# q and k loaded in 32 by 32 strips and transposed by VectorE instead of TensorE

### What does this kernel compute?

```python
B, H, S, D = 4, 8, 576, 64                      # attention, window 64
scores = q @ k.transpose(0, 1, 3, 2) / sqrt(D)
scores = where((rel >= 0) & (rel < 64), scores, -1e9)      # rel = query position - key position
attn = softmax(scores) @ v
x = attn.transpose(0, 2, 1, 3).reshape(2304, 512)
h = x @ w_in                                     # 512 x 2048
x = (h - tanh(h)) @ w_out                        # 2048 x 512
# second stage: cosine routing, top 1 of 8 experts, tokens grouped by expert
out[mask] = gate * (relu(x[mask] @ w1[e]) @ w2[e])         # w1 512 x 1024, w2 1024 x 512
```

### Which lines change?

For the woven groups (groups 8 to 47, units 4 to 23) q and k are loaded differently. Tokens modulo 32 go to 32 partitions, and each head's 64 columns are cut into two strips of 32 columns that go to different quarters of the partitions. A transpose of every 32 by 32 block then puts the columns on the partitions and the tokens along the row, the layout that the scores need. VectorE does it from the loaded tile straight into the q and k tiles, so these groups have no TensorE transposes and no copy from PSUM. A unit is loaded with 8 issues for each of its one or two parts in place of 4, in runs of 32 elements (128 bytes) in place of 64 (256 bytes). The load of a later unit into the same buffer waits for VectorE's transposes in place of TensorE's. The factor 1/8 of the scores moves from the copy of q to the instruction that masks and takes the maximum (its multiplier) in all groups.

```diff
--- before.py
+++ after.py
@@ -272,7 +272,7 @@
 
 
         def psT(g):
-            return grouped((5, 0)[g % 2] if g < FIRST else 5)
+            return grouped((5, 0)[g % 2])
 
         def psS(g):
             return grouped((1, 2)[g % 2] if g < FIRST else 5)
@@ -324,7 +324,7 @@
             return (one, 0, GB), (two, GB, 2 * GB)
 
         def loads_of_qk(u):
-            return 4 * len(parts(u))
+            return 8 * len(parts(u))
 
         def loads_of_v(u):
             return sum(3 if w % GP == 0 else 2 for w, _, _ in parts(u))
@@ -393,6 +393,20 @@
             for h in range(2):
                 at = (H * (w // GP) + 2 * (u % PAIRS) + h) * NB + GB * (w % GP)
                 eng.dma_start(to[:, start:end, h, :], blocks[:, at:at + end - start, :]).then_inc(loaded, 16)
+
+        def strips(u):
+            return qk[buffer_of(u)][:].rearrange("p b h d -> p (b h d)").rearrange("p (x b c d) -> p x b c d", x=2, b=2 * GB, c=2)
+
+        def load_strips(eng, u, loaded):
+
+            for x, rows_of in enumerate((q, k)):
+                for h in range(2):
+                    for half in range(2):
+                        at = 32 * (2 * h + half)
+                        for w, start, end in parts(u):
+                            first_row = (H * (w // GP) + 2 * (u % PAIRS) + h) * S + GT * (w % GP)
+                            strip = bass.AP(rows_of.tensor, first_row * D + 32 * half, [[D, 32], [32 * D, 2 * (end - start)], [1, 32]])
+                            eng.dma_start(strips(u)[at:at + 32, x, start:end, :, :].rearrange("p b c d -> p (b c) d"), strip).then_inc(loaded, 16)
 
         def load_q(eng, u, part, loaded):
             load_blocks(eng, q_blocks, qk[buffer_of(u)][0:WINDOW], u, part, loaded)
@@ -418,10 +432,11 @@
         @block.sync
         def _(sp):
             def load_qk_unit(u):
-                wait(sp, qk_transposed, 2 * u - 2 if u >= PAIRS + 2 else 2 * u - 6)
-                for part in parts(u):
-                    load_q(sp, u, part, qk_loaded[u % 2])
-                    load_k(sp, u, part, qk_loaded[u % 2])
+                if u >= PAIRS + 2:
+                    sp.wait_ge(qk_evacuated, 2 * u - 2)
+                else:
+                    sp.wait_ge(qk_transposed, 2 * u - 6)
+                load_strips(sp, u, qk_loaded[u % 2])
 
             def load_v_unit(u):
                 wait(sp, attended, 2 * u - 2 if u >= PAIRS + 2 else 2 * u - 6)
@@ -924,25 +939,34 @@
             carries = [0]
 
             def evacuate(g):
-                i, hp = g % 2, pair_of(g)
-                dve.wait_ge(qk_transposed, g + 1)
+                i, hp, u, a = g % 2, pair_of(g), g // 2, g % 2
+                if g < FIRST:
+                    dve.wait_ge(qk_transposed, g + 1)
+                elif a == 0:
+                    dve.wait_ge(qk_loaded[u % 2], 16 * sum(loads_of_qk(before) for before in earlier(u)))
 
                 wait(dve, scored, g - 1)
                 for h in range(2):
                     rows = slice(h * D, (h + 1) * D)
-                    dve.tensor_scalar(qbd[i][rows, :, h, :], psT(g)[rows, :, 0:WINDOW], float(D) ** -0.5, None, ALU.mult)
+                    if g < FIRST:
+                        dve.tensor_copy(qbd[i][rows, :, h, :], psT(g)[rows, :, 0:WINDOW])
+                    else:
+                        dve.transpose(qbd[i][rows, :, h, :], strips(u)[rows, 0, GB * a:GB * a + GB, :, :].rearrange("p b c d -> p b (c d)"))
                 wait(dve, scored, g if g % 2 else g - FIRST + 2)
                 if window_of(g) % GP:
                     carries[0] += 1
                     dve.tensor_copy(kT[hp][:, 0, :], kT[hp][:, GB, :]).then_inc(carried, 1)
                     dve.wait_ge(carried, carries[0])
-                dve.tensor_copy(kT[hp][:, 1:1 + GB, :], psT(g)[:, :, WINDOW:P]).then_inc(qk_evacuated, 1)
+                if g < FIRST:
+                    dve.tensor_copy(kT[hp][:, 1:1 + GB, :], psT(g)[:, :, WINDOW:P]).then_inc(qk_evacuated, 1)
+                else:
+                    dve.transpose(kT[hp][:, 1:1 + GB, :], strips(u)[:, 1, GB * a:GB * a + GB, :, :].rearrange("p b c d -> p b (c d)")).then_inc(qk_evacuated, 1)
 
             def mask_max(g, units):
 
                 for u in units:
                     last = dve.tensor_tensor_reduce(sm[g % 4][:, u, :], psS(g)[:, u, :], (mask0 if window_of(g) % GP == 0 and u == 0 else mask)[:],
-                                                    -1.0, -2.0 * MASKED, ALU.add, ALU.min, nmx[:, g % 4, u:u + 1])
+                                                    -float(D) ** -0.5, -2.0 * MASKED, ALU.add, ALU.min, nmx[:, g % 4, u:u + 1])
                 if units[-1] == GB - 1:
                     last.then_inc(maxed, 1)
 
@@ -1311,14 +1335,9 @@
                 u, a = g // 2, g % 2
                 if g == 0:
                     pe.wait_ge(first_qk_loaded[PAIRS], 64)
-                elif g < FIRST:
+                else:
                     pe.wait_ge(first_qk_loaded[u], 64)
-                elif a == 0:
-                    pe.wait_ge(qk_loaded[u % 2], 16 * sum(loads_of_qk(before) for before in earlier(u)))
-                if g < FIRST:
-                    wait(pe, qk_evacuated, g - 1)
-                else:
-                    pe.wait_ge(maxed, g)
+                wait(pe, qk_evacuated, g - 1)
                 for v in range(GB):
                     last = pe.transpose(psT(g)[:, v, :], qk[buffer_of(u)][:, GB * a + v, :, :].rearrange("p h d -> p (h d)"), ident[:])
                 last.then_inc(qk_transposed, 1)
@@ -1328,8 +1347,7 @@
                 if g == 0:
                     pe.wait_ge(pads_zeroed, 2)
                 pe.wait_ge(qk_evacuated, g + 1)
-                if g < FIRST:
-                    wait(pe, maxed, g - 1)
+                wait(pe, maxed, g - 1 if g < FIRST else g)
                 for u in range(GB):
                     last = pe.matmul(psS(g)[:, u, :], qbd[i][:, u, :, :].rearrange("p h c -> p (h c)"), kT[hp][:, u:u + 2, :],
                                      start=True, stop=True)
@@ -1392,8 +1410,6 @@
                     transpose_p(g)
                 if (g := begun(s, LAG_SCORE)) is not None:
                     score(g)
-                if (g := begun(s, 0)) is not None:
-                    transpose_qk(g)
 
             def products(to, stationary, moving, start, stop):
```

### What does the profiler show before the change?

The page is one execution under the profiler, slowest core; times in us unless marked ns, Lnnn a source line. Parts: engine busy times, 40 slices in busy tenths (PEclk is TensorE's granted clock), DMA queues, the critical chain, the costliest instruction groups (busy, mean ns, idle before and its releaser), DMA issues. The chain is left out here.

```text
span 831.3 us, 16229 instructions
## 1 busy us (share of the span) xinstructions
PE 799.9 (96%) x4681; PEld 692.4 (83%) x4682; DVE 474.3 (57%) x1419; ACT 368.1 (44%) x906; POOL 201.7 (24%) x275
## 2 busy tenths in 40 slices
PE   7899999999999999999999999889999999999992
PEld 6888888888888888888888988768888888888871
DVE  7666555775577557755773576835553613416522
ACT  4555554434443444344432323525653624435523
POOL 4457521222222212221222011321111111111111
PEclk9999999999999999999999999989999999999996
DMA  9872222342223222322210540144663416144410
GB/s 181 240 242 58 46 64 52 86 91 62 50 84 92 59 52 92 89 64 60 82 55 4 192 138 1 39 143 154 237 243 128 145 47 233 51 157 180 171 45 21
DMA packets 106437, 87.86 MB, mean 106 GB/s; under 512 B 79138, under 2 KB 80290, under 8 KB 106370
## 3 DMA queue, kind: packets, MB, share of 16 engines
q1 hardware_dynamic: 98530, 74.92, 29.9%
q0 software_dynamic: 4608, 11.32, 4.2%
q10 hardware_dynamic: 3232, 0.79, 0.5%
HBM read 148.68 MB, written 11.46 MB: 193 GB/s over the span
## 5 line engine op out<-in xcount | busy, mean ns | idle before, releaser
L1401 PE MATMUL banks<-xh,win_h 128*128 128x384 f32 x384 | 135.5, 353 | 1.5 <-issue 0.8
L1403 PE MATMUL banks<-xh,win_l 128*128 128x384 f32 x384 | 129.0, 336 | 0.0
L1402 PE MATMUL banks<-xl,win_h 128*128 128x384 f32 x384 | 128.7, 335 | 0.0
L1030 DVE TENSOR_TENSOR gl<-gf,gh 128x384 fp32r<-128x384 f32 x96 | 56.2, 585 | 110.7 <-ACT gh L756 110.7
L1403 PE MATMUL banks<-wout_h,gl 128*128 128x512 f32 x288 | 114.0, 396 | 0.0
L1402 PE MATMUL banks<-wout_l,gh 128*128 128x512 f32 x288 | 113.7, 395 | 0.0
L558 POOL TENSOR_TENSOR sm<-sm,rr 128x384 f32<-128x384 f32 x48 | 48.4, 1007 | 267.6 <-DVE rr L955 267.3
L1401 PE MATMUL banks<-wout_h,gh 128*128 128x512 f32 x288 | 112.7, 391 | 0.0
L756 ACT CAST gh<-gf 128x384 fp32r<-128x384 f32 x96 | 49.3, 513 | 140.4 <-PE banks L1403 86.1
L749 ACT ACTIVATE gf<-banks 128x384 f32<-128x384 f32 x96 | 47.2, 491 | 139.0 <-PE banks L1403 136.7
L1271 DVE TENSOR_TENSOR hTl<-banks,hTh 128x512 fp32r<-128x512 f32 x48 | 31.1, 687 | 94.2 <-ACT hTh L879 94.0
(11 more groups left out here) (224 smaller groups left out, 1510.2 us busy)
## 6 DMA issues: line engine op xcount, KB each, us to landing
w1raw<-in_moe_w_dram SPq DMA_DIRECT2D x100, 512.0 KB
w2raw<-in_moe_w_dram SPq DMA_DIRECT2D x100, 512.0 KB
x2T<-unit_embeddings SPq DMA_DIRECT2D x20, 256.0 KB
junk<-unit_embeddings SPq DMA_DIRECT2D x20, 256.0 KB
x_rows<-x SPq DMA_DIRECT2D x6, 768.0 KB, 5.1
wout_raw<-in_moe_w_out_dram SPq DMA_DIRECT2D x4, 1024.0 KB, 7.1
win_raw<-in_moe_w_in_dram SPq DMA_DIRECT2D x3, 1024.0 KB, 10.1
vw<-in_v_dram SPq DMA_DIRECT2D x16, 192.0 KB, 3.0
```

Source lines behind the costliest of these rows:

```text
L1030: dve.tensor_tensor(gl[c % 2][:], gf[c % 2][:], gh[c % 2][:], ALU.subtract).then_inc(g_split, 1)
L1401: pe.matmul(to, sh, mh, start=start, stop=False)
L1402: pe.matmul(to, sh, ml, start=False, stop=False)
L1403: return pe.matmul(to, sl, mh, start=False, stop=stop)
```

### What were the times without the change?

| | us |
|---|---|
| median of 3 executions | 834.2 (833.33 to 834.5) |
| span of the profiled execution | 831.3 |
| TensorE matmul busy | 799.9 (96%) |
| VectorE busy | 474.3 (57%) |
| ScalarE busy | 368.1 (44%) |
| GpSimd busy | 201.7 (24%) |

### What was predicted before the run?

From about 37 to 425 us TensorE's instruction stream was taken as the bound. 834.2 - 14 for the removed transposes and wait + 3.5 for loading gave about 824; predicted 824.5 us, range 819 to 832.

### Did it help?

New time over old: 0.9964, so close to no change.

| | before | with the change |
|---|---|---|
| median of 20 executions, us | 834.13 | 830.56 |
| lowest to highest, us | 833.12 to 835.21 | 828.78 to 835.12 |
| ratio | | 0.9964, 95% interval 0.9953 to 0.9975 |

A forecast was written before the change was run, and what follows sets the result against it.

The forecast's parts named there:

- What leaving out TensorE's transposes brings: TensorE's stream, woven groups: 0.33 us for each of 40 groups, 13 us, plus one 1.23 us wait in the first block: 14 us.
- That VectorE's side costs nothing: VectorE, woven groups: copies of q (0.35 us each) and k become same-size transposes from SBUF; little change, as VectorE has spare time.
- What the loads cost: Sync queue, first block: doubled issues delay later loads and stall TensorE; 1 to 5 us taken off, say 3.5.
- tens of us to spare: Loads from the second block on: they have tens of us to spare.
- The delay of the queue itself: Sync queue, first block: units 4 and 5 delay everything behind them by about 10 us, unit 6 by 5 more.
- the weights as tight: First block, loads: weights for step 4 also get tight; no separate size given.
- That the lag of two steps swallows most of a stall: Second products: their two-step lag hides most of a 4 us stall, but the scores are in TensorE's order.
- Short rows: Loads, in the slower case: 128-byte rows cost as much transfer time as 256-byte rows.
- The strongest way to the other side: First block: weights and units 4 to 7 10 us or more late, TensorE stands about 16 us, 836 us; slower 0.09.

### Why was the prediction wrong?

Forecast were 824.5 us, a gain of 9.6 (its own sum, 834.2 - 14 + 3.5, gives 823.7); measured were 830.56, a gain of 3.6, a little over a third of it. The range, 819 to 832, held the time. The main cause: the change doubles the number of loads that the sync queue issues for q and k, other loads wait behind them in that queue, and TensorE stops twice for those others. With only the loads put back (q and k then laid out wrongly, every compute instruction the same) the kernel took 821.5 us, 13.2 ahead of the kernel before, so the loads cost 9.7 us of a gain of 13.2.

- **What leaving out TensorE's transposes brings: right.** The forecast took 0.33 us for each of 40 groups and one wait of 1.2 us, 14 us in all. Measured were 13.2 us with the old loads: there 2.0 us were gained by the first woven group's product with v, where the wait was, and 0.29 us for each group from there on.
- **That VectorE's side costs nothing: right.** VectorE's transposes of 32x32 blocks took 370 ns for half of q and 379 ns for k, against 352 and 357 ns for the copies from PSUM that they replace. So VectorE is busy for 1.12 us per group (2 x 0.370 + 0.379) in place of 1.06, and TensorE is spared 0.29 us. The Trainium skill (VectorE: DVE Perf Modes, Rules for kernel authors) calls VectorE's transpose the fastest way for 32x32 blocks. These numbers agree as far as the two ways of this case go; what makes 32x32 blocks enough here is the layout that the loads give.
- **What the loads cost: the step that failed.** The forecast took off 3.5 us for the start of the dense layers, mostly a stall for the third woven pair of groups (unit 6), and said that from the second block of tokens on the loads have tens of us to spare. Measured were 9.7 us, at two places, and at neither did an engine wait for q or k. The delay of the queue itself was forecast well enough: about 10 us at the start of unit 6's loads and 5 more at their end, measured 7.5 and 4.5. The data of unit 6 were in time: VectorE transposed them at 70.5 us without a wait. Only where the first stop was taken away did VectorE wait for them, 1.9 us, and TensorE did not stop for it.
  - In the first block the forecast named the weights as tight. They were, but not where it looked. It asked when the product that uses them comes. What stopped was GpSimd: it waited 10.2 us for the third piece of w_in and has the softmax rows of a woven group behind that wait in its order, and TensorE stood 4.6 us for those. With that piece of w_in issued ahead of the strips of the second woven unit the kernel took 825.5 us, 5.7 better than the change as set against the kernel before.
  - After the first block the forecast looked at the deadlines of the loads of q and k and not at those of the loads behind them. The rows of expert embeddings, which VectorE multiplies with x, share the queue. Behind the 16 issues of a unit that crosses two batches, 8.9 us long in place of 5.1, one of them came 4.2 us late for VectorE, and TensorE stood 3.7 us. With these rows issued between lots of four strips the kernel took 826.8 us, 4.4 better than the change by the same measure. With both new orders it took 822.1 us, 12.5 ahead of the kernel before.
- **That the lag of two steps swallows most of a stall: wrong for these stalls.** It covers the second products. A woven group's pieces stand in TensorE's order too and have no such slack, and after a stop TensorE ran at 1.2 GHz in place of 2.4 for some us: from 264 to 270 us the granted clock was 0.50, and the step from group 29 to 30, 10.5 us with the old loads, took 16.6. Among the 20 executions the five with a mean granted clock of 0.985 took 828.8 to 830.0 us and the three at 0.981 or below 832.5 to 835.1, so a part of the spread goes with the clock.
- **Short rows: not shown to cost anything.** With doubled issues but 256-byte rows the kernel took 829.5 us, 5.3 ahead of the kernel before, where the change is 3.6 ahead; the intervals do not separate the two. With both new orders and 128-byte rows the stretch from group 8 to 46 took 369.2 us, with the old loads 369.3. The Trainium skill (DMA: Bandwidth & Descriptors, Why small descriptors are slow) gives a fixed cost per packet that makes short ones dearer. The queue's packets went from 98530 to 131042 for the same 74.92 MB, and their share of the DMA engines' time rose from 29.9% to 31.6%, so the trace agrees, and shows it to be small here.
- **Removal and added issues are not additive.** The issues doubled in the kernel before, with its transposes on TensorE, cost 1.5 us; doubled in the kernel without them they cost 8. VectorE's wait for the row of expert embeddings was 1.9 us in the one and 3.1 in the other (4.2 in the change), and only without the transposes did the clock fall after that stop. Without the transposes the slack was gone even with the old loads: VectorE then waited 0.31 us for this row, and in the kernel before not at all. How much of the difference is the clock's was not tried by itself.

The strongest way to the other side that the forecast named, weights and units late by 10 us through the whole first block and TensorE standing for 16, was the right family and too dark: the first block lost about 6 us.

### What carries over to other kernels?

When a change adds issues to a queue, list what stands behind them in its order and when each of those is wanted, also by engines that have nothing to do with the change; in the change the added loads were all in time and the ones behind them were not. An engine freed of work reaches its next wait sooner, so price both sides of that wait together. Before a good change is given up for such a loss, try the queue's order: here it brought back 9.0 of 9.7 us with the same loads.

### What did the runs show of the hardware?

- An issue on the sync queue did not halve with the data. Issues of 96 KB and of 48 KB, 64 partitions in 256-byte rows, were both about 0.64 us apart. Issues with half as much each were 0.47 us apart, nearly the same in 128-byte rows (four mostly in 1.87 to 2.00 us) and in 256-byte rows on half the partitions (four mostly in 1.78 to 1.97). So a load cut in two occupies the queue for 1.5 times as long or more (5.1 us for 8 issues, 7.5 for 16 cut by partitions, 7.6 to 9.1 for the 16 strips of one unit).
- Three fp32 transposes of 128x128 in a full TensorE stream cost 0.29 us, 0.10 us each, while the profile gives each 0.27 us.
- The granted clock of TensorE halved after single stops of 3.0, 3.5, 3.7, 3.8 and 4.6 us and did not after stops of 1.6 and 2.0 us. After the one of 3.7 us it was 0.50 until 270 us, 5.7 us later, and the stop cost 6.2 us of lead over the kernel before.
